# Where two weight pairs are split among the FF1 rounds, and how the last output tile is computed and stored

### What does this kernel compute?

```python
x = attn_out.transpose(0, 2, 1, 3).reshape(B * S, H * D)     # 2304 x 512
# first layer, 512 -> 1024 -> 512
h = x @ w_in
solu = h * softmax(h)
ln = (solu - mu) / np.sqrt(var + 1e-06) * g_ln
x = ln @ w_out
# second layer, 512 -> 2048 -> 512
h = x @ w_in2
g = np.where(h >= 1, h, np.where(h <= -1, 0.0, (h + 1) ** 2 / 4))
out = g @ w_out2
```

### Which lines change?

Pairs 3 and 6 begin one round later, at rounds 7 and 11 in place of 6 and 10, and their third parts thus fall into rounds 9 and 13, ahead of the pairs that are split there whole. Pairs 1, 2, 4, 5, 7 stay in their rounds.

The very last output tile is computed in two halves of 256 columns, each with six matmuls, a PSUM bank, an addition and a store of its own. The second bank is free once the tile that used it has been added.

```diff
-        EARLY_PAIR, LATE_PAIRS = {2: 0, 6: 3, 10: 6}, {5: (1, 2), 9: (4, 5), 13: (7,)}
+        EARLY_PAIR, LATE_PAIRS = {2: 0, 7: 3, 11: 6}, {5: (1, 2), 9: (4, 5), 13: (7,)}
...
+        def parts_of(i, t):
+
+            half = DM // 2
+            return (slice(0, half), slice(half, DM)) if (i, t) == (N2 * NP - 1, T2 - 1) else (slice(0, DM),)
...
             def store(i):
                 g = i // NP
                 for t in range(T2):
-                    sp.wait_ge(added, i * T2 + t + 1)
-                    sp.dma_start(out[g * G2 + t * P:g * G2 + (t + 1) * P, :], acc[:, t, :]).then_inc(stored[t], 16)
+                    rows = slice(g * G2 + t * P, g * G2 + (t + 1) * P)
+                    for part, cols in enumerate(parts_of(i, t)):
+                        sp.wait_ge(added, i * T2 + t + part + 1)
+                        sp.dma_start(out[rows, cols], acc[:, t, cols]).then_inc(stored[t], 16)
...
-            for one in stored:
-                sp.wait_ge(one, 16 * N2)
+            for t in range(T2):
+                sp.wait_ge(stored[t], 16 * (N2 - 1 + len(parts_of(N2 * NP - 1, t))))
...
             def add_out(i, t):
                 m = i * T2 + t
                 dve.wait_ge(o_done, m + 1)
-                if i % NP == 0:
+                if len(parts_of(i, t)) > 1:
+                    for part, cols in enumerate(parts_of(i, t)):
+                        dve.wait_ge(o_done, m + part + 1)
+                        dve.wait_ge(added, m - T2 + 1)
+                        dve.tensor_tensor(acc[:, t, cols], ps_o[(m + part) % 4][:, cols], acc[:, t, cols],
+                                          ALU.add).then_inc(added, 1)
+                elif i % NP == 0:
...
-                    for c in range(2):
-                        q = ((1, 3), (0, 2))[c][t // (T2 // 2)]
-                        cols = slice(t % (T2 // 2) * P, (t % (T2 // 2) + 1) * P)
-                        for x, w in TERMS:
-                            last = pe.matmul(ps_o[m % 4], gs[j][q][:, x, cols], o_ring[j][:, w, c, :],
-                                             start=(c == 0 and (x, w) == (0, 0)), stop=(c == 1 and x == 1))
-                    last.then_inc(o_done, 1)
+                    for part, to in enumerate(parts_of(i, t)):
+                        if part:
+
+                            pe.wait_ge(added, m - 2)
+                        for c in range(2):
+                            q = ((1, 3), (0, 2))[c][t // (T2 // 2)]
+                            cols = slice(t % (T2 // 2) * P, (t % (T2 // 2) + 1) * P)
+                            for x, w in TERMS:
+                                last = pe.matmul(ps_o[(m + part) % 4][:, to], gs[j][q][:, x, cols], o_ring[j][:, w, c, to],
+                                                 start=(c == 0 and (x, w) == (0, 0)), stop=(c == 1 and x == 1))
+                        last.then_inc(o_done, 1)
```

### What did one profiled run look like?

How to read it: one execution, slowest core, us unless ns; L and a number is a source line. 1 busy time by engine, 2 the same in 40 slices (tenths; PEclk the granted TensorE clock), 3 DMA queues, 4 the chain that set the end, 5 groups by cost and what they waited for, 6 DMA issues and landing times.

```text
span 661.7 us, 10659 instructions
## 1 busy us (share of the span) xinstructions
PE 648.7 (98%) x4086; PEld 567.6 (86%) x4086; DVE 436.9 (66%) x681; ACT 268.4 (41%) x502; POOL 302.0 (46%) x229
## 2 busy tenths in 40 slices
PE   8989999999999999999999999999999999999998
PEld 5878888878878888998999899999999999999896
DVE  6679785175275177037777777777777777777776
ACT  2353576266355156144334333443343333333331
POOL 3468157557547126315544544356445432222232
PEclk9999999999999999999999999999999999999999
DMA  8996404675675407043454444754444558554412
GB/s 333 402 406 256 129 0 175 239 261 217 239 265 211 175 1 286 0 174 136 171 200 194 178 175 176 247 198 175 175 180 187 200 185 314 202 205 196 176 65 95
DMA packets 30865, 129.03 MB, mean 195 GB/s; under 512 B 2784, under 2 KB 12000, under 8 KB 22624
## 3 DMA queue, kind: packets, MB, share of 16 engines
q1 hardware_dynamic: 30384, 128.01, 50.3%
q10 hardware_dynamic: 432, 0.36, 0.2%
HBM read 100.57 MB, written 27.79 MB: 194 GB/s over the span
## 4 chain that ended last, share of the span: by engine, by line
PE 74%; DMA 10%; SPq 5%; POOL 4%; DVE 3%; ACT 3%; issue 1%; ACTq 0%; DVEq 0%
PE psum L1142 29%; PE psum L1122 25%; PE psum L1066 8%; PE psum L1035 8%; DMA o_by_pair<-outs 6%; DMA qk<-qk 2%; DMA outs_raw<-w_out 2%; PE psum L1048 1%; SPq L337 1%; POOL win L464 1%; SPq L341 1%; POOL qk L460 1%; DVE gate L904 1%; ACT junk L625 1%; ACT lnT L636 1%
## 5 line engine op out<-in xcount | busy, mean ns | idle before, releaser
L535 POOL TENSOR_TENSOR gs<-gate,gs 128x384 fp32r<-128x384 f32 x96 | 117.4, 1223 | 224.4 <-ACT gs L711 224.4
L1142 PE MATMUL psum<-o_ring,gs 128*128 128x512 f32 x864 | 200.7, 390 | 0.0
L1142 PEld LDWEIGHTS psum<-o_ring,gs 128*128 128x128 f32 x864 | 161.7, 188 | 33.1 <-DVE acc L918 0.3
L1122 PE MATMUL psum<-toks,w_ring 128*128 128x384 f32 x1008 | 179.8, 335 | 1.1 <-ACT kept L688 1.1
L1122 PEld LDWEIGHTS psum<-toks,w_ring 128*128 128x128 f32 x1008 | 175.8, 188 | 3.7 <-ACT kept L688 1.7
L1035 PE MATMUL psum<-win,xs 128*128 128x512 f32 x432 | 103.2, 394 | 1.5 <-DVE xs L785 1.5
L711 ACT ACTIVATE gs<-gate 128x384 fp32r<-128x384 f32 x96 | 50.5, 526 | 129.2 <-DVE gate L906 129.2
L894 DVE TENSOR_TENSOR sums<-psum,kept 128x384 f32<-128x384 f32 x72 | 40.0, 557 | 86.1 <-PE psum L1122 86.0
L1035 PEld LDWEIGHTS psum<-win,xs 128*128 128x128 f32 x432 | 79.8, 188 | 18.0 <-DVE xs L785 2.0
L906 DVE SCALAR_TENSOR_TENSOR gate<-sums,gate 128x384 f32<-128x384 f32 x72 | 88.2, 1224 | 2.5
L1066 PE MATMUL psum<-lnT,wout 128*128 128x512 f32 x384 | 88.2, 390 | 0.0
(11 more groups left out here) (79 smaller groups left out, 605.4 us busy)
## 6 DMA issues: line engine op xcount, KB each, us to landing
w_ring<-w_by_pair SPq DMA_DIRECT2D x24, 1792.0 KB, 8.9
o_ring<-o_by_pair SPq DMA_DIRECT2D x24, 1024.0 KB, 4.8
w_by_pair<-pieces SPq DMA_DIRECT2D x8, 1792.0 KB, 8.4
kv<-kv SPq DMA_DIRECT2D x16, 512.0 KB, 13.8
o_by_pair<-outs SPq DMA_DIRECT2D x8, 1024.0 KB, 10.9
qk<-qk SPq DMA_DIRECT2D x15, 512.0 KB, 13.7
out<-acc SPq DMA_DIRECT2D x18, 256.0 KB, 6.8
outs_raw<-w_out SPq DMA_DIRECT2D x8, 512.0 KB, 6.2
```

Of the source, the lines that this page charges most:

```text
L535: pool.tensor_tensor(gs[i % 2][q][:, 1, :], gate[:, n % 2], gs[i % 2][q][:, 0, :].bitcast(F32), ALU.subtract).then_inc(gate_lo, 1)
L1122: last = pe.matmul(bank, w_ring[j][:, w, a, k, :], toks[g % 2][:, t, b, k, :], start=(first and k == 0 and (w, t) == (0, 0)), stop=(last_o ...
L1142: last = pe.matmul(ps_o[m % 4], gs[j][q][:, x, cols], o_ring[j][:, w, c, :], start=(c == 0 and (x, w) == (0, 0)), stop=(c == 1 and x == 1))
```

### What were the times without the change?

| what | before |
|---|---|
| time, median of 3 | 663.96 us |
| the profiled execution's own time | 663.59 us |
| its span | 661.7 us |
| TensorE busy | 648.7 us (98%) |
| VectorE busy | 436.9 us (66%) |
| ScalarE busy | 268.4 us (41%) |
| GpSimd busy | 302.0 us (46%) |
| granted TensorE clock | full speed in all 40 slices |
| start of the turn before round 9's h to start of y (round 5, for comparison: 96.88 to 104.12) | 144.03 to 152.70 |
| the same of round 13 | 192.59 to 201.89 |
| the last six tile stores, issue, from start to end | 653.13 to 659.55 |

### What was predicted before the run?

The prediction took TensorE, 98% busy, to bound the kernel. The rounds' terms, -1.4 + 2.5 - 2.1 = -1.0 us, and a gain of 0.3 us at the end led to 662.7 us, range 660.5 to 664.2.

### Faster or slower?

About level: a run takes 0.18% less time than it did.

The changed kernel takes 662.37 us (median of 22 runs, 661.47 to 664.26), the kernel before, run beside it, 663.71 us (22 runs, 662.48 to 665.4). The ratio is 0.9982, 95% interval 0.9974 to 0.9990: 1.2 us faster, with 0.7 to 1.7 us as the interval.

A forecast was written before the change was run, and what follows sets the result against it.

The forecast's parts named there:

- Round 9 should lose nothing, 1.4 us gained: Round 9, turn to y: with pair 3's sums behind round 7's `xs`, the wait goes, 1.4 us gained.
- Pair 5 should land 4.8 us later and round 12's h lose 2.5 us: Pair 5's load lands at about 178.8 us, not 174.0; round 12's h starts at about 188.1, not 185.6: +2.5 us.
- Round 13 should gain 2.1 us although pair 6 lands late: Round 13: pair 6 lands 5 us later, but VectorE waits after `xs` of round 13 is made; 2.1 us gained.
- The way to slower that was named: Pair 6's late landing delays round 13's turn about 2 us, then pair 7; end at 665 us; slower by over 0.3%: 0.06.
- The last tile should give 0.3 us: Kernel end: last addition from 0.69 to near 0.4 us, store halved, six more matmuls about 0.1 us; gain 0.3 us.
- the smaller store: Kernel end: the last store becomes half as large; no separate time was given for it.
- The sum was -1.0 us for the rounds: Rounds 9, 12 and 13 together: -1.4 + 2.5 - 2.1 = -1.0 us.

### Why was the prediction right?

The forecast was 662.7 us, 1.3 us less than before; the measurement is 1.2 us less (interval 0.7 to 1.7). The steps hold one by one. TensorE bounds the kernel, so each is a wait of TensorE: for the first product of a round ("h"), for its transposes ("turn"), or for the product with `w_out` after rounds 9 and 13 ("y").

The main cause of the outcome is that the change takes away two waits, of 1.4 us in round 9 and 2.1 us in round 13, and makes a new one of 2.2 us in round 12, because pair 5's weights land at 178.80 us in place of 174.04; the last tile adds 0.5 us. That is 1.8 us; the profiled execution of the changed kernel began round 6 0.33 us later, so its span is 1.4 us shorter.

**Round 9 should lose nothing, 1.4 us gained.** It held: from turn to y 7.26 us in place of 8.67. VectorE no longer stands for pair 3's raw weights in round 6, where it had stood for 3.04 us, so the row maxima, `xs` and `lnT` of rounds 7 to 9 come in time. With pair 3 moved alone it took 7.23 us; with pair 3 in its old place, in two other kernels, 9.30 and 8.31 us.

**Pair 5 should land 4.8 us later and round 12's h lose 2.5 us.** It landed at 178.80 (forecast 178.8), and h started at 188.10 (forecast 188.1). This is the main cause of the small outcome: the change moves pair 3's third part behind round 9's normalisation, its put goes out at 162.04 in place of 156.97, and that put gates the load of pair 5. All three engines that split pairs stood idle for that load, GpSimd for 11.4 us, and the cast of `xs` for round 12 came behind the split. The loss against a round without a wait was 2.16 us; the forecast said 2.5, because it counted from a start at 185.6 where 185.94 was due (the turn at 185.15 and 0.79 us), this execution being 0.33 us late at round 6.

That it is not GpSimd's work, the 11.4 us show for which it stood idle before the split; that it is pair 3's late third part and not the other pair, the runs showed. With pair 6 moved alone round 12 had no wait and the kernel took 0.9977 of the time before; with pair 3 moved alone the wait was there, and the kernel took 1.0100. Two moves that are worth -1.5 and +6.6 us when each is made alone are not worth their sum together, but -1.2 us with the last tile: pair 3's move makes pair 6 land late as well (193.5 in place of 188.9), which pair 6's own move then bears. And with pair 3's third part put back into round 8, and pair 4's sums taken ahead of `xs` so that this opened no other wait, pair 5 landed at 173.66, TensorE waited nowhere in these rounds, and the kernel took 0.9947 of the time before: the full gain, of which the change leaves some 2.2 us unused. That kernel differs from the changed one by two edits; with the first alone round 12's wait was gone too, but 2.5 us were lost in the middle of round 9's y (24.23 us to the h behind it, in place of 21.76), and that kernel took 663.81 us, no less than before (ratio 1.0008).

**Round 13 should gain 2.1 us although pair 6 lands late.** It held: from turn to y 7.24 us in place of 9.30, and 7.26 us with pair 6 moved alone. VectorE waited 0.63 us for the weights at 193.55, after `xs` of round 13 was made. The way to slower that was named, 2 us lost at the turn of round 13, did not come; in the kernel with pair 3 moved alone, where VectorE still wants pair 6 in round 10 and the weights land as late, such a wait did come (2.94 us).

**The last tile should give 0.3 us.** It gave 0.5 us: the stretch from the closing additions to the end fell from 11.06 to 10.59 us, and to 10.57 us in the kernel with this part alone. By the times, the kernel with this part alone can't be told from the one before (ratio 0.9987, 0.9975 to 1.0000). The addition and the six matmuls more were sized rightly (0.2 us net); the smaller store was named without a price, the forecast left 0.1 us for it, and it brought some 0.3 us. The Trainium skill's page "DMA: Bandwidth & Descriptors", section "Anatomy of one DMA — SWDGE (gpsimd) path", gives a DMA a fixed part of about 2 us and a part that grows with the bytes; that holds for DMAs issued by GpSimd, and by its fit 256 KB would take 2.6 us and 128 KB 2.3 us. Here SyncE issues the stores, and the profile shows 2.0 us to land for 256 KB and 1.8 us for 128 KB: less, but with the same small difference for half the bytes.

The sum was -1.0 us for the rounds and came out as 74.73 - 76.01 = -1.28 us; with -0.47 us at the end and +0.33 us of scatter before round 6 it makes the -1.4 us between the two profiled spans.

That the total fits to 0.1 us is in part luck: the same rounds with all pairs in their old places took 76.01 us in one profiled execution and 74.97 us in another, since the waits of rounds 9 and 13 grow and shrink with the landing of the weights. What the runs bear out is the sign of each step and the place of the new wait.

### What carries over to other kernels?

Before a piece of work is moved to where its engine is free, look for what its end releases: here two buffer sets made the end of one split the start of a load that was 17 us away from being used, and 5 us more there cost more than the wait that the move removed. Read the idle time of the engines downstream: where all of them stand for a DMA, ask what holds back its issue. And do not price two moves one at a time when they share such a ring: here one alone lost 1%, the other alone gained 0.2%, and both together, with the last tile's part, gained 0.2%.

### What was not expected of the hardware?

Sums on VectorE whose operands all lie in SBUF (128 x 256, f32) took 0.42 us when GpSimd was not splitting beside them. With the third part in round 8, one began at 159.67 and took 2.61 us, to 162.28, while a split on GpSimd ran from 159.44 to 161.99; with pair 4's sums first, one took 1.56 us, from 155.92 to 157.48, while GpSimd's splits ended at 157.20. `solu` on VectorE, which also reads PSUM, took its usual 1.28 us beside the same splits. The Trainium skill's page "SBUF — State Buffer", section "SBUF: two separate sides", says that the two engines share a pair of ports as an exclusive lock held for a whole instruction, and that a VectorE operation with two SBUF inputs needs it against a GpSimd operation that reads SBUF. These rows agree, the VectorE operation ending 0.3 us after GpSimd's both times. So a move in time on GpSimd stretched one VectorE instruction sixfold here.

TensorE's granted clock fell to 0.50, its lower level of 1.2 GHz, in the profile of the kernel with pair 3 moved alone, around 198 to 201 us, behind waits of 1.75, 2.94 and 1.39 us with 5.8 and 1.1 us of matmuls between them; 12 matmuls took 4.44 us in place of 3.0. A single wait of 1.92 us (the changed kernel) or of 2.18 us (the third part in round 8) left it at 1.00 in the profiled executions. In other executions the mean clock was lower: in 7 of 10 with the third part in round 8, in 13 of 22 with the change, in none of 4 where TensorE waits nowhere in these rounds; but it was also below 1.0 in 13 of 25 of the kernel before. A lower mean need not come from these rounds at all: in the profile of the kernel with the last tile alone (mean 0.994) the clock was 0.69, 0.50 and 0.96 in the stretches 8 to 12, 12 to 16 and 16 to 20 us, and 1.00 from there to round 13. Whether the short wait costs something by way of the clock in part of the executions stays open.

The start of the kernel scatters more than this change is worth: round 6 began between 125.45 and 127.62 us in seven profiled executions whose code up to there is the same. The latest, 127.62, is the execution whose clock fell between 8 and 20 us; without it the range ends at 126.48. Differences of a microsecond are better read from stretches with a common start than from spans, and from more than one execution, since these stretches differed by 1.0 us with the pairs unmoved.
